# Queries turned by VectorE in 32 by 32 blocks, sum stores among block stores, and a weight split moved within its step

## What was changed

Three things are changed. Queries are no longer loaded with 96 queries on the partitions, turned by TensorE in three transposes and copied by ScalarE; they are loaded in pieces of 32 elements (128 bytes), 4 transfers a unit instead of 2, and VectorE turns them in one instruction of 32 by 32 blocks. In the sixth chunk the three stores of plain blocks, formerly ahead of all stores of sums, stand between them. In the fifth chunk, where a step splits two weights of the second layer pair, the second one is split behind the step's hidden activation.

```diff
-        q_raw = sb("q_raw", [QT, 2, NJ, 2, D])
+        q_raw = sb("q_raw", [P, 2, HALF // TB, TB])
-        past_ring = sb("past_ring", [P, P])
+        past_ring = sb("past_ring", [P, P + 6 * TB])
...
+        q_blocks = q.rearrange("b (g a) (s n i) (c d) -> b g s a c i n d", a=2, s=2, i=TB, d=TB)
...
             def load_q(b, u):
                 if u >= 2 or not b.at(1):
-                    sp.wait_ge(q_turned, b.times(NU, u - 1))
+                    sp.wait_ge(q_swapped, u - 1)
                 for a in range(2):
-                    sp.dma_start(q_raw[:, u % 2, :, a, :], q_v[1 + u // NU, u // 2 % KD, u % 2, :, :, a, :]
-                                 ).then_inc(q_loaded[u % 2], DMA)
+                    for c in range(D // TB):
+                        at = a * D + c * TB
+                        sp.dma_start(q_raw[at:at + TB, u % 2], q_blocks[1 + u // NU, u // 2 % KD, u % 2, a, c]
+                                     ).then_inc(q_loaded[u % 2], DMA)
...
-            for o in range(3):
-                store_out_block(o)
-            for m in range(MT):
-                sp.wait_ge(y_stored[m], DMA * NS)
-            sp.wait_ge(blocks1_stored, 8 * DMA * NP)
-            load_ops1(0, 0)
-            for h in range(WITH_ATTENTION, len(SUMS)):
+            for i, h in enumerate(range(WITH_ATTENTION, len(SUMS))):
+                if i < 3:
+                    store_out_block(i)
+                if i == 2:
+                    for m in range(MT):
+                        sp.wait_ge(y_stored[m], DMA * NS)
+                    sp.wait_ge(blocks1_stored, 8 * DMA * NP)
+                    load_ops1(0, 0)
                 store_sum(h)
                 if h + 2 < len(SUMS):
                     load_sum(h + 2)
...
             def attention_slot(b, s):        # ScalarE
                 u, r = divmod(s, 3)
                 w = q_unit(s)
-                if w is not None:
-                    act.wait_ge(q_turned, b.times(NU, w + 1))
-                    copy_q(bank_a)
-                    if w % 2 == 0:
-                        copy_k(bank_a)
+                if w is not None and w % 2 == 0:
+                    act.wait_ge(k_turned, b.times(KD, w // 2 + 1))
+                    copy_k(bank_a)
...
                     if layer == 1 and c.at(NS - 1):          # ScalarE, and the same on VectorE
-                        for n in range(second_weights(f - 1), second_weights(f)):
+                        for n in range(second_weights(f - 1), second_weights(f))[0:1]:
                             split_w(NF + n)
...
+                    if layer == 1 and c.at(NS - 1):          # behind the hidden activation
+                        for n in range(second_weights(f - 1), second_weights(f))[1:]:
+                            split_w(NF + n)
...
             def attention_slot(b, s):        # VectorE
                 u, r = divmod(s, 3)
+                w = q_unit(s)
+                if w is not None:
+                    if w == 0:
+                        dve.wait_ge(scores_ready, NU)
+                    dve.wait_ge(q_loaded[w % 2], 4 * DMA * (w // 2 + 1))
+                    nc.vector.transpose(q_t[:], q_raw[:, w % 2].rearrange("p n i -> p (n i)")).then_inc(q_swapped, 1)
...
             def attention_slot(b, s):        # TensorE
                 u, r = divmod(s, 3)
                 if r == 1 and u < NUT:
-                    pe.wait_ge(q_copied, b.times(NU, u + 1))
+                    pe.wait_ge(q_swapped, u + 1)
...
                 w = q_unit(s)
-                if w is not None:
+                if w is not None and w % 2 == 0:
                     pe.wait_ge(p_copied, b.times(NU, max(w - 1, 0)))
-                    if w % 2 == 0:
-                        pe.wait_ge(kv_pooled, kv_count(b, 0, w // 2))
-                        nc.tensor.transpose(bank_a[:, HALF:HALF + SP_], k_sum[:].rearrange("n a d -> n (a d)"),
-                                            ident[0:SP_, 0:SP_]).then_inc(k_turned, 1)
-                    pe.wait_ge(q_loaded[w % 2], b.times(2 * DMA * KD, 2 * DMA * (w // 2 + 1 - KD)))
-                    for j in range(NJ):
-                        mm = nc.tensor.transpose(bank_a[:, j * QT:(j + 1) * QT],
-                                                 q_raw[:, w % 2, j].rearrange("p a d -> p (a d)"),
-                                                 ident[0:QT, 0:QT])
-                    mm.then_inc(q_turned, 1)
+                    pe.wait_ge(kv_pooled, kv_count(b, 0, w // 2))
+                    nc.tensor.transpose(bank_a[:, HALF:HALF + SP_], k_sum[:].rearrange("n a d -> n (a d)"),
+                                        ident[0:SP_, 0:SP_]).then_inc(k_turned, 1)
```

More of the change, by code:

```diff
@@ L73, in attention_two_mlps @@
     NJ = HALF // QT
+    TB = 32
     NU = KD * 2
@@ L383, in attention_two_mlps @@
         q_turned = sem("q_turned")
+        q_swapped = sem("q_swapped")
         k_turned = sem("k_turned")
@@ L1512, in chunk @@
                             square1(ahead, (f + 2) % NF)
+                    if layer == 1 and c.at(NS - 1):
+                        for n in range(second_weights(f - 1), second_weights(f))[1:]:
+                            split_w(NF + n)
                     if attention:
```

## What the kernel has to compute

```python
k_p = k.reshape(B, H, Sp, 8, D).mean(axis=3)      # B 8, H 8, S 576, D 64, Sp 72
v_p = v.reshape(B, H, Sp, 8, D).mean(axis=3)
attn = softmax((q @ k_p.T) / sqrt(D))             # with 1e-9 added to the sum
x = (attn @ v_p).transpose(0, 2, 1, 3).reshape(B * S, H * D)    # 4608 x 512
x = square(maximum(x @ moe_w_in, 0)) @ moe_w_out                # 512 -> 2048 -> 512
h = x @ moe2_w_in
g = where(h >= 1, h, where(h <= -1, 0, (h + 1) ** 2 / 4))
out = g @ moe2_w_out
```

## The kernel as it stood

| | before |
|---|---|
| Time, median of 3 | 1652.98 us (1651.96 to 1655.3) |
| Profiled execution, its time | 1654.82 us |
| Span of the profiled execution | 1652.7 us |
| TensorE busy | 1629.3 us (99%) |
| VectorE busy | 1042.7 us (63%) |
| ScalarE busy | 896.2 us (54%) |
| GpSimd busy | 357.1 us (22%) |
| Transfer engines, share of 16 | 65.0% |
| Mean granted TensorE clock | 0.996 |

### One profiled run, no edit

One profiled execution on the slowest core, in us unless ns is written; L12 is line 12 of the kernel. 1 busy time (PEld: TensorE's weight loads), 2 busy tenths in 40 slices (PEclk: granted clock), 3 DMA queues, 4 the chain that ended last, 5 costly groups with the idle time before them and its releaser, 6 DMA issues.

```text
span 1652.7 us, 23736 instructions
## 1 busy us (share of the span) xinstructions
PE 1629.3 (99%) x9142; PEld 1372.9 (83%) x9142; DVE 1042.7 (63%) x1299; ACT 896.2 (54%) x1387; POOL 357.1 (22%) x383
## 2 busy tenths in 40 slices
PE   9999999999999999799999999999999999999998
PEld 7777777777777777588888888889989988998898
DVE  5665465565654653534793487669667956795684
ACT  5554444444444453457555744775576557555743
POOL 5343566676664311301001000000000000000000
PEclk9999999999999999899999999999999999999999
DMA  6563779869765769357856785566657565756563
GB/s 166 154 173 102 217 239 276 252 200 281 212 194 152 217 208 318 128 209 245 299 185 246 257 297 195 199 231 235 216 179 273 192 217 182 276 182 221 194 216 133
DMA packets 214704, 353.96 MB, mean 214 GB/s; under 512 B 46656, under 2 KB 157248, under 8 KB 197696
## 3 DMA queue, kind: packets, MB, share of 16 engines
q1 hardware_dynamic: 214592, 352.44, 65.0%
HBM read 261.10 MB, written 91.29 MB: 213 GB/s over the span
## 4 chain that ended last, share of the span: by engine, by line
PE 94%; DVE 2%; SPq 2%; ACT 1%; issue 1%; DMA 1%; POOL 0%; ACTq 0%; DVEq 0%; POOLq 0%
PE ps_y L1709 14%; PE ps_h L1667 14%; PE ps_y L1759 14%; PE ps_y L1801 8%; PE ps_a L1801 8%; PE ps_a L1759 8%; PE ps_h L1759 6%; PE ps_a L1807 4%; PE ps_y L1807 4%; PE ps_h L1801 3%; PE ps_a L1617 2%; PE ps_a L1641 2%; PE ps_a L1654 2%; PE ps_h L1807 1%; PE ps_a L1631 1%; SPq L637 1%
## 5 line engine op out<-in xcount | busy, mean ns | idle before, releaser
L1667 PE MATMUL ps_h<-xc,w_hi 128*128 128x512 f32 x752 | 242.0, 403 | 0.0
L1759 PE MATMUL ps_y<-w_hi,xc 128*128 128x512 f32 x672 | 218.7, 389 | 0.0
L1709 PE MATMUL ps_y<-g_hl,w_hi 128*128 128x512 f32 x640 | 205.9, 403 | 0.4 <-DVE g_hl L1303 0.4
L1297 DVE TENSOR_TENSOR sq_f<-act_f 128x512 f32<-128x512 f32 x80 | 74.6, 933 | 156.1 <-ACT act_f L1012 155.8
L1667 PEld LDWEIGHTS ps_h<-xc,w_hi 128*128 128x128 f32 x752 | 134.4, 188 | 38.7 <-issue 15.3
L1120 ACT CAST ring<-g_early 128x1024 fp32r<-128x1024 f32 x96 | 100.4, 1046 | 92.1 <-PE ps_a L1801 28.1
L1759 PEld LDWEIGHTS ps_y<-w_hi,xc 128*128 128x128 f32 x672 | 126.2, 188 | 26.1
L1667 PE MATMUL ps_h<-xc,w_lo 128*128 128x512 f32 x376 | 147.5, 392 | 0.0
L1709 PEld LDWEIGHTS ps_y<-g_hl,w_hi 128*128 128x128 f32 x640 | 114.8, 188 | 29.8 <-issue 10.0
L1801 PE MATMUL ps_a<-xc,ring 128*128 128x256 f32 x1152 | 137.8, 280 | 0.0
L842 POOL TENSOR_TENSOR kv_raw<-kv_raw 72x512 f32<-72x512 f32 x112 | 136.6, 1220 | 4.4
(11 more groups left out here) (170 smaller groups left out, 3107.0 us busy)
## 6 DMA issues: line engine op xcount, KB each, us to landing
xc<-w_out_ops SPq DMA_DIRECT2D x84, 1024.0 KB, 5.1
xc<-w_in_ops SPq DMA_DIRECT2D x48, 1536.0 KB, 6.8
xc<-w_in_ops SPq DMA_DIRECT2D x48, 256.0 KB, 7.4
stage<-in_moe_w_in SPq DMA_DIRECT2D x32, 256.0 KB, 3.7
stage<-in_moe_w_out SPq DMA_DIRECT2D x32, 256.0 KB, 4.6
xc<-attn_out_hl SPq DMA_DIRECT2D x16, 512.0 KB, 4.8
stage<-in_moe_w_in SPq DMA_DIRECT2D x64, 128.0 KB, 2.6
w_in_ops<-sum_hi SPq DMA_DIRECT2D x16, 512.0 KB, 3.8
```

The lines of the kernel that those rows point to most:

```text
L1297: nc.vector.tensor_tensor(sq_f[:, f % 2, :], act_f[:, f % 2, :], act_f[:, f % 2, :], ALU.mult).then_inc(square_done, 1)
L1667: mm = nc.tensor.matmul(ps_h[:, f % 2, :], left[:, f, kd * P:(kd + 1) * P], xc[:, buf, right, kd, :], start=(kd == 0 and n == 0), stop=(kd ...
L1709: mm = nc.tensor.matmul(ps_y[:, m, :], left, right, start=(f == 0 and n == 0), stop=(f == NF - 1 and n == 2))
L1759: mm = nc.tensor.matmul(bank, lhs, rhs[:, at, 0:DM], start=(not more and j == 0 and i == 0), stop=(j == 1 and i == 2), skip_group_check=True)
```

## A guess before measuring

TensorE was taken to bound the attention stage and to wait for g_hl (the hidden activation) behind it. Queries 20, sums' stores 9 and split 1 summed to 30 us gained: 1623 us, range 1612 to 1640.

## On the chip

The kernel now needs 0.88% less time.

| | before | after |
|---|---|---|
| Time, median | 1653.97 us (4 runs, 1651.96 to 1655.3) | 1639.51 us (4 runs, 1636.5 to 1641.26) |
| Ratio | | 0.9912, 95% interval 0.9893 to 0.9931 |
| Profiled execution: time, span | 1654.82, 1652.7 us | 1641.26, 1639.2 us |
| TensorE busy | 1629.3 us | 1619.5 us |
| VectorE busy | 1042.7 us | 1049.6 us |

The kernel became 14.5 us faster by the medians; 30 were forecast.

What follows compares the result with a forecast made beforehand.

Steps and rivals of the forecast that it cites:

- TensorE bounds the attention stage, so its transposes come off the end.: Attention stage: TensorE busy 100.00 of the 100 us from 200 on, so work taken from it comes off the end.
- 0.138 us a transpose, 23 us in all, some 20 of it gained.: Attention stage: dropping 168 query transposes at 0.138 us each frees 23 us, some 20 gained since neighbours overlap them.
- The wait of 12 us in the sixth chunk goes, and of its 14.5 us, 9 remain gained.: Sixth chunk, 660 to 700 us: storing the first sum behind one block recovers 9 us of the stall's 14.5.
- The mid-step split is worth 1 us.: Fifth chunk: splitting the step's second weight mid-step is worth about 1 us.
- The 128-byte pieces may fill the queues, so that VectorE stands before a late query and the kernel gets slower.: Attention stage: packets fill queues, VectorE and sums' stores wait, 30 us and some 7 more given back, 1660 us; slower 0.06.

## Looking back

### Why the forecast had the direction and the mechanisms right, and the size at half

The measured gain is 14.5 us (1653.97 to 1639.51) against 30 forecast. The time lies 0.5 us inside the slow end of the stated range, 1612 to 1640, and one of its four executions outside (1641.26). Its main cause is the queries: with that part alone the kernel took 1644.93 us against 1654.9, 10 us. The stores of the sums alone gave 4 us (1650.95 against 1654.9), because the stall that they were to remove came back two sums later.

**"TensorE bounds the attention stage, so its transposes come off the end."** Right. In the attention stage the steps of the kernel after start earlier and earlier, by 0.21 to 0.26 us for most units and by 10.0 us in all, and TensorE stays busy 99.98 us of the 100 from 200 us on.

**"0.138 us a transpose, 23 us in all, some 20 of it gained."** This term was mis-sized, and it is the first step that failed. Three transposes of a unit are busy for 0.41 us, but that counts 0.07 us for which their end overlaps the next matmul and 0.09 us of a pause ahead of the matmul of the values that is there without them too. What is left is 0.25 us, or 0.083 us a transpose from start to start. With the three done twice on TensorE the kernel grew by 13 us (1654.54 to 1667.38), and such a place by 0.25 us; taken away they give back the same 0.25 us a unit, 14 us for 56 units. The pause stays because the matmul of the values begins its first weight load only about as the matmul ahead of it ends (0.07 us before that end in the traces, with the transposes in front and without), while the loads of the dense matmuls start 0.23 us ahead of their own. The Trainium skill's page "TensorE: Matmul & The Clock Gate", in the section "Architectural detail: the array is 16× 32×32, not 1× 128×128", says that the queue can pull weight loads ahead of running matmuls; the trace here shows that this does not happen ahead of the values' loads of 72 by 64 elements. Off these 14 us comes what the new way costs: 1.7 us of waits for VectorE in the first chunk of the profiled executions, and some 2 us that were not traced to one place, which leaves 10. Of the 1.7 us, 1.3 come from a weight's load that stands behind the queries in SyncE's order, reached ScalarE and VectorE about 3 us late and held up VectorE's work behind it.

**"The wait of 12 us in the sixth chunk goes, and of its 14.5 us, 9 remain gained."** The forecast stored the first sum behind one block rather than behind three and an operand load, and took off 5.5 us for the third sum, whose store would still stand behind a block and that load. The mechanism was right, and the place where the stall would come back too; what it would cost there was not worked out, and that is the second step that failed. By the starts of the steps in the two traces, 13.5 us are gained up to the 9th step of the sixth chunk and 9.7 given back in the next four, 3.8 us net. The first store left 14.5 us earlier (636.4 us instead of 650.9), of which the chunk's own earlier start is 9.8; so it left 4.7 us earlier by the change in order, where some 10 were forecast, and it landed 4.5 us after its first issue instead of 12.5. The main cause of what was given back is the load of 1.75 MB of operands that was issued just ahead of the third sum's store: the store was issued as soon as the sum was ready, but landed 9.13 us later, and ScalarE, which may not round the fourth sum before, stood for 7.4 us ahead of the next hidden activation. With that load alone moved behind the fourth sum's store the landing took 4.30 us, the wait 3.1 us at most, and the kernel 1633.09 us, 6 us less than the change as it was made. In its trace the sixth chunk gains 10.4 us instead of 3.8. So the shortfall of this term (9 less 3.8, 5 us) is that one load's place in the queue; 3.7 of the 9.7 us given back remain there, behind a wait of 3.1 us for the second sum's store.

**"The mid-step split is worth 1 us."** Not separable in time: with it undone the ratio was 0.9923 (0.9908 to 0.9937) against 0.9912 (0.9893 to 0.9931). The medians lean by 1 us the way that was forecast.

**What was not foreseen.** The profiled execution, the slowest of the four, loses 2.2 us in the last steps of the fifth chunk, where the clock is at half from about 583 to 590 us (granted 0.53 in that stretch). It isn't the split alone: with the split undone the clock fell there too (0.57 over 4 us), and with the operand load moved (0.66 over 5 us). It stands behind a wait of 1.8 us for the probabilities; the kernel before has a wait of 2.0 us there and a clock of 1.00. A wait of 2.4 us stood ahead of the fall with the split undone, and left the clock at 1.00 with the queries' part alone. What decides it was not found.

**"The 128-byte pieces may fill the queues, so that VectorE stands before a late query and the kernel gets slower."** They did not: VectorE never stood idle for a query's landing. It did stand before a late weight, which cost the 1.3 us named above. The queue carried 34048 packets more (214592 to 248640 packets), and the share of the 16 transfer engines rose from 65.0% to 66.4%; the queries' loads landed in 2.1 us against 2.2.

The sum as measured in the profiled execution: 2.0 (ahead of the attention, by chance) + 10.0 − 2.2 + 3.8 = 13.6 us, which is the difference of the spans, 13.5 us. As forecast it was 20 + 1 + 9.

### What to carry to other kernels

Price work that is to leave a full engine by the distance from start to start, with and without it, and not by the busy time of its group: short matmuls overlap, and a pause that belongs to the next instruction stays (here 0.138 us by busy time, 0.083 from start to start). When transfers of one kind become more in number or wait for another engine, look at what stands behind them in the issuing order. When a store is moved up in a queue to end a stall, follow the whole chain of its kind: here the same dependence (the next sum waits until the last one is stored) met the next large transfer two sums later, and moving that one load as well was worth 6 us, more than the 4 of the first move. Large loads with slack belong behind the small stores that an engine waits for.

### What the runs showed of the hardware that was not expected

Small packets were far cheaper than the mean packet suggested. In the traces a packet of 256 bytes occupied an engine for 18.2 ns in the mean and one of 128 bytes for 13.0 ns, where the mean over all packets of the kernel before is 80 ns (65.0% of 16 engines' 1652.7 us over 214592 packets). Halving the pieces so costs 8 ns for each piece halved (twice 13.0 less 18.2); the queue as a whole was busy about 14 us more on each of 16 engines (66.4% of 1639.2 less 65.0% of 1652.7), spread over the 530 us of the attention stage, and VectorE never stood idle for a query's landing. The Trainium skill's page "DMA: Bandwidth & Descriptors", in the section "Why small descriptors are slow (HBM only)", puts the loss of small pieces down to a fixed cost in each packet; the two means agree with that in direction, since half the bytes take 0.71 of the time.

VectorE's block transpose of 128 by 288 float32 took 0.47 us, hardly more than ScalarE's copy of the same size that it made needless (0.40 us).

The granted clock after a stall is no simple matter of the stall's length: with 11.9 us of idle time, from 660 to 671 us, it was 0.51 from 662 to 676 us in the kernel before; behind a wait of 1.8 us it was 0.53 from 583 to 590 us in the kernel after. Behind a wait of 2.4 us it was 0.57 from 581 to 585 us in the kernel with the split undone, and 1.00 in the kernel with the queries' part alone; behind one of 2.0 us it was 1.00 in the kernel before. The stretches around the wait in the last two, in that order:

```profile
580.00:592.00 12.00, 9.63 (x52) 6.87 (x51) 6.91 (x10) 5.84 (x9) 0.91 (x1) 1.00 0.41 127
```

```profile
592.00:600.00 8.00, 5.98 (x31) 4.04 (x30) 5.52 (x9) 4.61 (x7) 0.91 (x1) 1.00 0.10 30
```
